# Seven-neighbour sums of the first two tiles: products accumulated by TensorE transposes in place of adds on VectorE

**Trace summary.** The page is one execution under the profiler, slowest core; times in us unless marked ns, Lnnn a source line. Parts: engine busy times, 40 slices in busy tenths (PEclk is TensorE's granted clock), DMA queues, the critical chain, the costliest instruction groups (busy, mean ns, idle before and its releaser), DMA issues.

```text
span 1242.1 us, 17152 instructions
## 1 busy us (share of the span) xinstructions
PE 1200.9 (97%) x5344; PEld 984.4 (79%) x5344; DVE 1037.4 (84%) x1696; ACT 825.1 (66%) x1473; POOL 50.9 (4%) x40
## 2 busy tenths in 40 slices
PE   2899999999999999999999999999999999999998
PEld 1677778888888888888888888888888888888886
DVE  8999998889888887988879898798978889767764
ACT  2686576675857667586665857667576775757654
POOL 5321300000000000000000000000000000000000
PEclk9999999999999999999999999999999999999999
DMA  6201110101001010010100001010010000000000
GB/s 186 97 28 69 36 36 13 36 14 33 17 1 36 13 36 14 0 44 4 36 14 33 16 0 36 14 36 13 0 49 1 1 14 1 13 1 1 13 1 26
DMA packets 13650, 32.03 MB, mean 26 GB/s; under 512 B 1280, under 2 KB 7424, under 8 KB 13568
## 3 DMA queue, kind: packets, MB, share of 16 engines
q1 hardware_dynamic: 13568, 31.19, 7.4%
HBM read 24.89 MB, written 6.29 MB: 25 GB/s over the span
## 4 chain that ended last, share of the span: by engine, by line
PE 86%; DVE 11%; ACT 2%; issue 1%; DMA 0%; POOL 0%; DVEq 0%; SPq 0%; ACTq 0%; POOLq 0%
PE hidden L361 42%; PE sum_tail L376 8%; PE sum_main L374 8%; PE sum_tail L379 8%; PE sum_main L378 8%; PE sum_main L375 8%; DVE act_lo L662 3%; DVE mixed L617 2%; DVE act_full L689 2%; DVE product L612 1%; PE turned L392 1%; DVE curve L671 1%; DVE act_full L674 1%; DVE result L612 1%; PE turned L406 1%
## 5 line engine op out<-in xcount | busy, mean ns | idle before, releaser
L505 ACT ACTIVATE act_hi<-act_full 128x512 fp32r<-128x512 f32 x512 | 322.9, 631 | 269.7 <-DVE act_full L674 231.1
L662 DVE TENSOR_TENSOR act_lo<-act_full,act_hi 128x512 fp32r<-128x512 f32 x512 | 356.2, 698 | 85.4 <-ACT act_hi L505 76.1
L378 PE MATMUL sum_main<-act_lo,down_hi 128*128 128x512 f32 x512 | 200.6, 392 | 8.0 <-DVE act_lo L662 8.0
L374 PE MATMUL sum_main<-act_hi,down_hi 128*128 128x512 f32 x512 | 205.1, 401 | 0.0
L361 PE MATMUL hidden<-in_hi,up_hi 128*128 128x512 f32 x512 | 201.7, 394 | 1.0 <-DVE act_full L689 0.7
L361 PE MATMUL hidden<-in_lo,up_hi 128*128 128x512 f32 x512 | 200.4, 391 | 0.5 <-DVE in_lo L624 0.5
L361 PE MATMUL hidden<-in_tail,up_tail_lo 128*128 128x512 f32 x512 | 200.4, 391 | 0.0
L361 PE MATMUL hidden<-in_tail,up_tail_hi 128*128 128x512 f32 x512 | 200.4, 391 | 0.0
L361 PE MATMUL hidden<-in_hi,up_lo 128*128 128x512 f32 x512 | 200.3, 391 | 0.0
L376 PE MATMUL sum_tail<-act_hi,down_tail 128*128 128x512 f32 x512 | 199.9, 390 | 0.0
L375 PE MATMUL sum_main<-act_hi,down_lo 128*128 128x512 f32 x512 | 199.9, 390 | 0.0
(11 more groups left out here) (58 smaller groups left out, 1117.8 us busy)
## 6 DMA issues: line engine op xcount, KB each, us to landing
x_win<-in_x SPq DMA_DIRECT2D x14, 960.0 KB
out<-result SPq DMA_DIRECT2D x16, 384.0 KB, 2.3
raw_down<-in_moe_w_out SPq DMA_DIRECT2D x8, 384.0 KB, 4.2
raw_up<-in_moe_w_in SPq DMA_DIRECT2D x8, 256.0 KB, 3.1
raw_up_tail<-in_moe_w_in SPq DMA_DIRECT2D x16, 128.0 KB, 3.4
x_win<-in_x SPq DMA_DIRECT2D x2, 945.0 KB
logits<-in_weight_gen SPq DMA_DIRECT2D x16, 112.0 KB, 2.0
x_win<-in_x SPq DMA_DIRECT2D x2, 3.0 KB
```

The lines of the kernel that those rows point to most:

```text
L374: nc.tensor.matmul(main[:, :], down_hi[m][:, q, :], hi[:, :], start=first, stop=False)
L378: nc.tensor.matmul(main[:, :], down_hi[m][:, q, :], lo[:, :], start=False, stop=final)
L505: nc.scalar.activation(act_hi[q % 4][:, :], act_full[q % 2][:, :], ACT.Copy).then_inc(act_hi_ready, 1)
L662: nc.vector.tensor_tensor(act_lo[q % 4][:, :], act_full[q % 2][:, :], act_hi[q % 4][:, :].bitcast(FP32), ALU.subtract).then_inc(act_lo_rea ...
```

**Starting point.**

| | us |
|---|---|
| median of 3 runs (range) | 1243.44 (1242.83 to 1244.33) |
| profiled execution, span | 1242.1 |
| TensorE matmuls busy | 1200.9 (97%) |
| VectorE busy | 1037.4 (84%) |
| ScalarE busy | 825.1 (66%) |
| GpSimd busy | 50.9 (4%) |

**Task.**

```python
w = np.exp(weight_gen - np.max(weight_gen, axis=-1, keepdims=True))
w = w / (np.sum(w, axis=-1, keepdims=True) + 1e-09)
x_pad = np.concatenate([np.zeros((B, 6, D)), x], axis=1)           # B, S, D = 2, 4096, 192
x_unf = x_pad[:, np.arange(S)[:, None] + np.arange(7)[None, :], :].reshape(B, S, 7, H, D // H)
x = np.einsum('bshk,bskhg->bshg', w, x_unf).reshape(B * S, D)

h = x @ moe_w_in                                                   # 192 x 2048
x = np.where(h >= 1, h, np.where(h <= -1, 0, (h + 1) ** 2 / 4)) @ moe_w_out

h = x @ moe2_w_in
out = (h - np.tanh(h)) @ moe2_w_out
```

**Modification.** For tiles 0 and 1 the six adds on VectorE go. Each of the seven products is turned by eight transposes of TensorE that accumulate in two PSUM banks, so the sum arises in the turned form; the products rotate through three buffers. Before, the summed tile was turned once by eight transposes. Tile 1's products are turned in chunks 1 and 3 to 8 of the first phase. Tile 2 goes from the order of two products and then two adds, with two buffers, to product and add by turns, and its softmax moves from the second phase into the first, its sum wholly into the second. Tile 0's x is loaded from ScalarE's queue, the rows of the tokens themselves first, then the halo; the product of the own token comes first. GpSimd starts on the weights only when VectorE has made tile 0's last product, its four parts are signalled one by one, and ScalarE makes only two parts of the first piece ahead of the first chunk and all other parts of pieces 0 to 3 within the first phase.

```diff
+    SUM_STEPS = SOFTMAX_STEPS + K
...
+        def steps_before(s):
+            if isinstance(s, int) and s <= 2:
+                return s * SUM_STEPS
+            return s * ATT_STEPS - 2 * (ATT_STEPS - SUM_STEPS)
+        def summed_product(s, step):
+            n = s * K + step - SOFTMAX_STEPS
+            return n, (product, mixed, result)[n % 3]
+        SUM_BANKS = ((turned, hidden[0]), (sum_main[FIRST], sum_tail[FIRST]))
...
-        TILE1, TILE2, TILE3, TILE4 = Tile(0, 1, paired=True), Tile(1, 0, paired=True), Tile(1, 1), Tile(2, 0)
-        EARLY_STEPS = SOFTMAX_STEPS + 3
-        MIX2, MIX2_LATE = (5, 6, 7, 8, 9, 10, 11, 12, 13), (0, 1, 2, 3)
+        TILE1, TILE2, TILE3, TILE4 = Tile(0, 1, summed=True), Tile(1, 0), Tile(1, 1), Tile(2, 0)
+        EARLY_STEPS = SOFTMAX_STEPS + 1
+        MIX2, MIX2_LATE = (0, 1, 2, 3, 4, 5, 6, 7, 8, 9, 10, 12, 14), ()
         MIX3, MIX3_LATE = (8, 9, 10, 11, 11, 12, 13, 13, 14, 15), (0, 1, 2)
+        SPLITS0 = ((0, 0, 2), (0, 0, 3), (1, 1, 0), (1, 1, 1), (2, 1, 2), (2, 1, 3), (3, 2, 0), (4, 2, 1),
+                   (5, 2, 2), (6, 2, 3), (7, 3, 0), (8, 3, 1), (9, 3, 2), (10, 3, 3))
+        def splits(piece):
+            return tuple((q, piece + q // PARTS, q % PARTS) for q in range(2 * PARTS))
         PROLOGUE = [
-            Phase(FIRST, Tile(0, 0), 0, l0=0, bank0=1, sums=SECOND, new_weights=True, splits=2,
-                  attention=attend(TILE1, range(EARLY_STEPS, ATT_STEPS), range(10)), turn=TILE1, turn_at=(12, 14)),
-            Phase(FIRST, Tile(0, 1), CH, l0=CH, bank0=2, before=FIRST, before_bank0=1, splits=4,
+            Phase(FIRST, Tile(0, 0), 0, l0=0, bank0=1, sums=SECOND, new_weights=True, splits=SPLITS0,
+                  attention=attend(TILE1, range(EARLY_STEPS, SUM_STEPS), range(6))
+                  + attend(TILE2, SOFTMAX, (8, 9, 12, 13, 14, 15), exp=11), turn=TILE1, turn_at=(12, 14),
+                  turn_products=tuple(zip((1, 3, 4, 5, 6, 7, 8), range(SOFTMAX_STEPS, SUM_STEPS)))),
+            Phase(FIRST, Tile(0, 1), CH, l0=CH, bank0=2, before=FIRST, before_bank0=1, splits=splits(4),
                   mid=Tile(0, 0), mid_sums=SECOND,
-                  attention=attend(TILE2, SOFTMAX, (0, 0, 2, 3, 3, 3), exp=1)
-                  + attend(TILE2, MIXING[:len(MIX2)], MIX2)),
-            Phase(SECOND, Tile(0, 0), 2 * CH, bank0=0, before=FIRST, before_bank0=2, new_weights=True, splits=6,
+                  attention=attend(TILE2, MIXING[:len(MIX2)], MIX2)),
+            Phase(SECOND, Tile(0, 0), 2 * CH, bank0=0, before=FIRST, before_bank0=2, new_weights=True, splits=splits(6),
                   mid=Tile(0, 1), turn=TILE2, turn_at=(5, 7),
-                  attention=attend(TILE2, MIXING[len(MIX2):], MIX2_LATE)
-                  + attend(TILE3, SOFTMAX, (4, 5, 6, 7, 8, 8), exp=6)
...
+        def load_rows(queue, b):
+            queue.dma_start(x_win[b][:, HALO:J + HALO, :].rearrange("p r d -> p (r d)"),
+                            window(b, 0, 0, P, HALO, J + HALO)).then_inc(rows_loaded[b], 16)
+        def load_halo(queue, b):
+            queue.dma_start(x_win[b][2:P, 0:HALO, :].rearrange("p r d -> p (r d)"),
+                            window(b, 0, 2, P, 0, HALO)).then_inc(window_loaded[b], 16)
...
             sp.sem_inc(result_stored, 16)
-            load_tile(0, 0, batch_start=True)
-            load_piece(0)
+            load_logits(0, 0)
+            load_up(0)
+            load_second_partition(0)
+            load_logits(1, 0)
+            load_rows(sp, 1)
+            load_down(0)
+            load_halo(sp, 1)
+            load_second_partition(1)
             load_piece(1)
-            load_tile(1, 0, batch_start=True)
             load_piece(2)
             load_piece(3)
...
-                pool.wait_ge(weights_hi, piece + 1)
-                for lo, raw, hi in (
+                if piece == 0:
+                    pool.wait_ge(att_step, steps_before(1))
+                for part, (lo, raw, hi) in enumerate((
                     (up_lo[m][:, cols], raw_up[i][:, :], up_hi[m][:, cols]),
                     (up_tail_lo[m][:, cols], raw_up_tail[i][:, :], up_tail_hi[m][:, cols]),
                     (down_lo[m][:, chunks, :], raw_down[i][:, :, 0:P], down_hi[m][:, chunks, :]),
                     (down_tail[m][:, chunks, TAIL:P], raw_down[i][:, :, P:D], down_tail[m][:, chunks, 0:TAIL]),
-                ):
-                    last = nc.gpsimd.tensor_tensor(lo, raw, hi.bitcast(FP32), ALU.subtract)
-                last.then_inc(weights_lo, 1)
+                )):
+                    pool.wait_ge(weights_hi, piece * PARTS + part + 1)
+                    nc.gpsimd.tensor_tensor(lo, raw, hi.bitcast(FP32), ALU.subtract).then_inc(weights_lo, 1)
...
+                if ph.new_weights and q % PC == 0:
+                    pe.wait_ge(weights_lo, (ph.kind * PIECES + q // PC + 1) * PARTS)
...
+            def turn_product(s, step):
+                n, source = summed_product(s, step)
+                pe.wait_ge(att_step, steps_before(s) + step + 1)
+                for part, lo in enumerate((0, D - P)):
+                    for j in range(J):
+                        last = nc.tensor.matmul(SUM_BANKS[s][part][:, j * P:(j + 1) * P], source[:, j, lo:lo + P],
+                                                identity[:, :], is_transpose=True,
+                                                start=step == SOFTMAX_STEPS and j == 0,
+                                                stop=step == SUM_STEPS - 1 and j == J - 1)
+                    if step == SUM_STEPS - 1:
+                        last.then_inc(input_turned, 1)
+                if step < SUM_STEPS - 1:
+                    last.then_inc(product_turned, 1)
...
-                        pe.wait_ge(weights_lo, ph.kind * PIECES + q // PC + 1)
+                        pe.wait_ge(weights_lo, (ph.kind * PIECES + q // PC) * PARTS + 2)
                     up(ph, q)
-                    if ph.turn is not None and q in ph.turn_at:
+                    for slot, step in ph.turn_products:
+                        if slot == q:
+                            turn_product(ph.turn.s, step)
+                    if ph.turn is not None and q in ph.turn_at and not ph.turn.summed:
                         turn_input(ph.turn.s, ph.turn_at.index(q))
...
-            turn_input(0, 0)
-            turn_input(0, 1, bank=hidden[0])
+            for step in range(SOFTMAX_STEPS, SUM_STEPS):
+                turn_product(0, step)
...
+            load_rows(act, 0)
+            load_halo(act, 0)
             soften(0)
-            for piece in range(2):
-                for part in range(PARTS):
-                    split_part(piece, part)
+            for part in range(2):
+                split_part(0, part)
             soften(1)
             for part in range(2):
-                input_hi(0, 0, part, bank=(turned, hidden[0])[part])
+                input_hi(0, 0, part, SUM_BANKS[0][part])
...
+                elif tile.summed:
+                    n, target = summed_product(s, step)
+                    k = SUM_STEPS - 1 - step
+                    dve.wait_ge(att_step, done + SOFTMAX_STEPS)
+                    if k == K - 1:
+                        dve.wait_ge(rows_loaded[b], 16)
+                    elif k == K - 2:
+                        dve.wait_ge(window_loaded[b], 32)
+                    if s == 0 and n >= 3:
+                        dve.wait_ge(product_turned, n - 2)
+                    elif s == 1 and n <= K + 2:
+                        dve.wait_ge(input_turned, 2)
+                    elif s == 1:
+                        dve.wait_ge(product_turned, n - 3)
+                    ins = nc.vector.tensor_tensor(flat(target[:, :, :]), flat(x_win[b][:, k:k + J, :]),
+                                                  probs[:, :, k:k + 1].to_broadcast(head), ALU.mult)
...
-            for step in range(ATT_STEPS):
-                attention_step(Tile(0, 0, paired=True), step)
-            for step in SOFTMAX:
+            for step in range(SUM_STEPS):
+                attention_step(Tile(0, 0, summed=True), step)
+            for step in range(2):
                 attention_step(TILE1, step)
```

More of the change, by code:

```diff
@@ L112, in mixing_and_mlps @@
         turned = ctx.enter_context(nc.psum_tensor("turned", [P, TOK], FP32))
+        rows_loaded = [sem(f"rows_loaded{b}") for b in range(2)]
         window_loaded = [sem(f"window_loaded{b}") for b in range(2)]
         logits_loaded = [sem(f"logits_loaded{b}") for b in range(2)]
-        piece_loaded = [sem(f"piece_loaded{i}") for i in range(2)]
+        up_loaded = [sem(f"up_loaded{i}") for i in range(2)]
+        up_tail_loaded = [sem(f"up_tail_loaded{i}") for i in range(2)]
+        down_loaded = [sem(f"down_loaded{i}") for i in range(2)]
         halo_zeroed = sem("halo_zeroed")
@@ L131, in mixing_and_mlps @@
         att_step = sem("att_step")
+        product_turned = sem("product_turned")
         exp_ready = sem("exp_ready")
@@ L154, in mixing_and_mlps, with __init__ @@
```

(99 more changed lines are left out.)

**Predicted.** TensorE was taken as the limit from about 70 us on, VectorE before, with tile 0's sum holding the start. Start -3.7, first phase +1, second +1, third -1 gave -2.7 us: 1240.7 us, range 1237.0 to 1245.0.

**After the run.** Change in run time: -0.72%.

The kernel after the change takes 1234.53 us (median of 4 runs, 1233.76 to 1235.22), against 1243.13 us for the kernel before in the same comparison (1242.61 to 1244.33): ratio 0.9928, 95% interval 0.9915 to 0.9942, so 8.6 us or 0.7% faster. The profiled execution has a span of 1232.5 us against 1242.1.

The account below looks back on a forecast made before the run.

Parts of the forecast that it names:

- The start: Ahead of the first chunk: tile 0's sum ends near 20 us, the first chunk starts near 22 us, 3.7 us gained.
- The first phase: Chunks from 0: tile 1's turns add 5.5 us on TensorE, mostly fitting into its waits; net +1 us.
- The second and third phase: Second: slightly more on VectorE, +1 us; third: four VectorE steps fewer, of which TensorE sees about -1 us.
- GpSimd's late start: At the start: GpSimd moves behind tile 0's sum, whose steps take 2.02 us beside it, else 0.95; within the 3.7 us.

**Why the time fell by more than was forecast.**

The forecast was 1240.7 us, 2.7 us below the 1243.4 us measured until then; the kernel took 1234.5 against 1243.1 us, 8.6 us less. The direction was right and the size was not.

**The main cause.** Tile 0's weighted sum stands ahead of the first chunk. With its adds replaced by transposes that accumulate on TensorE, which had idled until 23.44 us, the first chunk starts at 18.25 us in place of 25.72. With tile 0's adds put back alone, and with them the order of products that needs the halo first, the kernel took 1239.71 us and the first chunk started at 23.50 us: 5.2 of the 8.6 us are this. With the adds of tiles 0 and 1 both put back, and the rest of the change kept, it took 1242.32 us: without the turned sums only some 1.4 us are left.

The table has by how many us TensorE starts a chunk earlier than in the kernel before, from one profiled execution of each kernel; chunk 17 is the second of the second phase, chunk 32 the first of the third, chunk 50 the third of the fourth, behind which the lead hardly moves. Pieces 4 to 7 are the second MLP's weights, which GpSimd makes in the second and third phase.

| kernel | chunk 0 | chunk 17 | chunk 32 | chunk 50 |
|---|---|---|---|---|
| after the change | 7.5 | 7.4 | 7.8 | 9.5 |
| with tile 0's adds | 2.2 | 2.2 | 2.5 | 4.3 |
| with the adds of tiles 0 and 1 | 2.4 | -0.4 | 0.0 | 1.7 |
| with one signal for each of pieces 4 to 7 | 8.2 | 8.2 | 5.7 | 6.2 |
| kernel before, with signals by part | 0.4 | 2.4 | 2.6 | 2.5 |

**The start, forecast to gain 3.7 us (first chunk at 22 us).** This step failed in size: it gained 7.5 us. The forecast had the sum end near 20 us; the last transpose ended at 17.0 us. The halo landed at 9.3 us and not at 10. Eight transposes had been put at 1.9 us, and 1.0 at the fast pace; they took 1.7 us only until about 12.5 us and 0.87 us from then on, so most products were turned at the faster pace. VectorE, which with three buffers can run only so far ahead of the turns, was done with the last product at 15.5 us; the forecast's chunk start at 22 us, less GpSimd's two subtractions at 1.4 to 2.0 us each, puts that product at 18 to 19 us. The subtractions took 1.27 and 1.41 us from 15.56 us on, more than half of it while TensorE was still turning: the weights were ready at 18.2 us. The early start of TensorE also paid once more: the first chunk's matmuls ran at the fast pace, so the lead at ScalarE's first pass was 9.1 us, 1.6 more than at the chunk's start.

**The clock.** TensorE's 128-column transposes in this trace go from about 0.22 us to 0.11 us each while nothing but transposes runs, between 8.86 and 12.5 us: half the pace and then the full one, the levels of 1.2 and 2.4 GHz. The granted clock of the profile's rows does not show this first step (it is given as 1.00 from 8 to 12.3 us); the durations do. In the kernel before the first chunk's matmuls took 0.63 us each, and 0.39 us later, from about 31.3 us on, and there too the granted clock reads 1.00 throughout. The page "TensorE: Matmul & The Clock Gate" of the Trainium skill, in "Part 4: PE-mode transpose", says that the fast level does not engage for transposes. The trace says otherwise here, and the measurement decides: by that page's rule, as an estimate, the last products would have been turned at 0.87 us for four, and the sum would have ended 3.9 us later, nine groups of four at 0.43 us more each.

**The first phase, forecast to cost 1 us.** By the starts of its chunks the lead went from 7.5 to 7.4 us, but that holds the 1.6 us which the fast pace gave in the first chunk; from ScalarE's first pass on the phase cost 1.7 us (9.1 to 7.4). The forecast had set the turns of tile 1 and a third GpSimd piece against the waits of TensorE and the steps that VectorE loses; that offset was there, and the rest of it a little larger than said (1.7 against 1). TensorE's six extra sets of eight transposes (5.2 us) fitted into what had been waits: from 31 to 70 us it was busy 39.00 of 39 us, against 35.06 before. Some of the 39.00 is the half pace from 29 to 33 us. With one signal for each of pieces 4 to 7, which leaves this phase as it is, the clock did not fall there in the profiled execution, TensorE was busy 37.87 us, and the lead at chunk 17 was no better for it, against that at chunk 0 (8.2 and 8.2, where the kernel after has 7.5 and 7.4): it fits that VectorE, busy 37.57 us, set the pace. Tile 1's turned sum was worth having: putting its adds back as well as tile 0's cost 2.6 us more.

**The second and third phase, forecast +1 and -1 us.** This step failed too: together they were put at nothing and gave -0.4 and -1.7 us by the starts of TensorE's chunks. The forecast saw in the third phase only that four steps of VectorE were gone. It put nothing for the part-by-part signals, although it had named the bursts: with one signal per piece GpSimd makes four subtractions in a row for over 5 us, and VectorE's steps beside them take about twice as long or more. When pieces 4 to 7 alone got one signal per piece again, the kernel took 1238.04 us, 3.2 us more by its ratio, and the waits of TensorE of 2.4 us in the second and 1.2 us in the third phase returned. One subtraction per chunk delays VectorE too (a 0.42 us clamp takes 1.04 us), but in portions that the lag of three chunks between the matmuls up and down can mostly hide: in the second phase of the kernel after waits of 0.2 to 1.4 us, 2.6 together, are left. The page "SBUF — State Buffer" of the Trainium skill, in "SBUF: two separate sides", calls the port pair that VectorE and GpSimd share an exclusive lock that a VectorE instruction with two SBUF inputs must take; the traces agree in that a product takes 1.98 us in place of 0.95 beside a GpSimd subtraction, while act_full, which reads PSUM, keeps its 0.68 us.

**The falls of the clock, which the forecast did not count.** A wait of 2.4 us cost more than itself. There are four of them in the traces: two in the kernel before (ended at 44.66 and 98.69 us), one with one signal for each of pieces 4 to 7 (93.16 us), and one with one signal for every piece but the first (99.69 us). Behind each the granted clock falls to 0.50 within a microsecond. Behind the second one of the kernel before, ten matmuls took 3.97 us in place of 2.27; at that place the lead of the kernel after grows by 4.2 us, from 3.9 to 8.1, about the wait and those 1.7 us. In the second phase of the kernel after the clock stays at 1.00.

**GpSimd's late start, which the forecast counted as part of the gain at the start.** It is worth nothing here. Without it the kernel took 1234.34 us: products took 1.98 and 2.02 us in place of 0.95, but TensorE, turning, was the slower partner. What it would be worth beside a sum by adds was not measured alone.

**How the parts add up.** The 1.4 us that are left without the turned sums are a net. In the profiled execution with the adds of both tiles, TensorE starts 2.4 us earlier, for all thirteen steps of tile 0's sum take 0.95 us with GpSimd behind them; it loses 2.8 us in the first phase, into which the softmax of tile 2 and more subtractions have moved; and it wins 0.4 and 1.7 us in the second and third, where the price of the bursts is gone. Tile 0's turned sum adds 5.2 us at the start and tile 1's 2.6 us in the first phase. That makes 9.2 us by the medians and 9.5 in the traces, against 8.6 by the medians, so some 0.6 us stay open. The 3.2 us of the signals for pieces 4 to 7 are not a further part: they lie inside the 1.4. Part-by-part signals alone, put into the kernel before, gave 1.5 us (ratio 0.9987, 0.9977 to 0.9997): there the gain came in the first phase, and the lead of 2.4 us at chunk 17 grew no further, since other waits for VectorE, of 1.0 to 1.7 us, stood in the second and third. With one signal per piece in the first phase too, the kernel took 1243.35 us; part of that is weights that came late, by 4.63 and 1.50 us, because the new placing of the splits counts on the signals by part. The order of the loads was not tried alone: in the trace the logits land at 5.0 us in place of 2.8 and the window with its halo at 9.3 in place of 7.0, so the loads come later than before, and the start is faster in spite of it.

**What to carry to other kernels.**

If one engine prepares what another waits for, let the waiting engine do the reduction, even at a higher price: the seven products took TensorE 8.2 us to turn and sum, against 1.9 us for the one turn of the finished sum, and still brought the first chunk 5.2 us forward. Follow each input of the first main step separately, and count a successor from the event that releases it and not from the end of the stage. Short interfering work of a helper engine is worth releasing piece by piece where the main engine has slack between the pieces: a burst of four subtractions cost a wait here that the same four, one per chunk, did not. Count a long wait of TensorE with the slower matmuls behind it.

**What the runs showed of the hardware that was not expected.**

Transposes alone bring TensorE to its fast pace: 0.87 us and then 0.44 us for four of 128 columns in fp32, the change coming at about 12.5 us in this trace, with only transposes, nearly back to back from 8.86 us, before it. The PSUM accumulation of fp32 transposes works as a sum over seven products with four tiles to a bank, at the same pace as plain ones (0.60 us for the group of four, as in the one turn of tile 1 in the kernel before). A wait of TensorE of 2.4 us is followed by a granted clock of 0.50, in all four places where these traces have one, and ten 512-column matmuls then took 3.97 us in place of 2.27. A wait of 1.2 us in the third phase of the kernel before has no such fall behind it; with waits of 1.31 and 0.41 us close together the clock fell in one kernel's trace and not in another's.
